# Two-scale attention and two feed-forward layers: the band of pairs 8 to 15 added by VectorE, and half of the transposes moved in one-chunk steps

### What does this kernel compute?

```python
# attention, for each of 32 heads
out_up = np.repeat(sm_attn(q_d, k_d, v_d), 4, axis=2)     # q_d, k_d, v_d: means of 4 positions
mask = np.abs(pos[:, None] - pos[None, :]) < 4
scores = np.where(mask, scale * q @ k.T, -1e9)
out = out_up + softmax(scores) @ v
# first layer
h = x @ w_in
solu = h * softmax(h)
x = ((solu - mean) / sqrt(var + 1e-6) * g_ln) @ w_out
# second layer
h = x @ w_in2
out = (h * cos(h)) @ w_out2
```

### What was edited?

`BANDED` is 8. From pair 8 on, TensorE writes no mask; each score block starts its own region. VectorE adds the bf16 mask to the scores and writes the sum into `pr` in SBUF, then takes the maximum and the difference from there. In steps with one chunk, the second half of the tile's transposes is issued behind the pair's results, and VectorE's and ScalarE's lists follow.

```diff
+BANDED = 2 * FRONT
# ScalarE, steps with a pair and chunks
-                    split_ln(t - 1, 1)
-                    copy_group_out(i)
+                    if len(chunks) == 2:
+                        split_ln(t - 1, 1)
+                        copy_group_out(i)
+                    else:
+                        copy_group_out(i)
+                        split_ln(t - 1, 1)
# VectorE, local_shift
+                if i >= BANDED:
+                    dve.wait_ge(prT_ready, 4 * (i - 1))
+                    nc.vector.tensor_tensor(pr[n][:], scores, band_bf[:].unsqueeze(1).broadcast_to([P, 2, SLOTS, KEYS]),
+                                            ALU.add).then_inc(banded, 1)
+                    dve.wait_ge(banded, i - BANDED + 1)
+                    scores = pr[n][:]
# VectorE, the loop
                 times_hidden(t)
+                if i is not None and len(chunks) == 1:
+                    add_scales(i)
                 if t >= FRONT:
                     split_ln(t - 1, 1)
-                if i is not None and chunks:
+                if i is not None and len(chunks) == 2:
                     add_scales(i)
# TensorE, scores
-                for h in range(2):
+                for h in range(2 if i < BANDED else 0):
                     nc.tensor.matmul(s_ps(i)[:, h, :], ident_bf[:], band_bf[:].rearrange("p s k -> p (s k)"),
                                      start=True, stop=False)
-                                                start=False, stop=(s == SLOTS - 1))
+                                                start=(i >= BANDED), stop=(s == SLOTS - 1 or i >= BANDED))
# TensorE, the loop
-                    if t and chunks:
+                    if len(chunks) == 2:
                         transpose_ln(t - 1, 1)
                     results(i)
-                    if t and not chunks:
+                    if t and len(chunks) < 2:
                         transpose_ln(t - 1, 1)
```

More of the change, by code:

```diff
@@ L310, in two_scale_attention_moe @@
         gscores_ready = sem("gscores_ready")
+        banded = sem("banded")
         max_ready = sem("max_ready")
```

### Where does the old version spend its time?

The page is one execution under the profiler, slowest core; times in us unless marked ns, Lnnn a source line. Parts: engine busy times, 40 slices in busy tenths (PEclk is TensorE's granted clock), DMA queues, the critical chain, the costliest instruction groups (busy, mean ns, idle before and its releaser), DMA issues.

```text
span 691.3 us, 12769 instructions
## 1 busy us (share of the span) xinstructions
PE 679.0 (98%) x4783; PEld 600.2 (87%) x4783; DVE 440.2 (64%) x806; ACT 407.5 (59%) x849; POOL 233.9 (34%) x315
## 2 busy tenths in 40 slices
PE   7999999999999999999999999999999999999998
PEld 4677889889889999999989989889899989898986
DVE  7888964654562324356888888965556676655553
ACT  4669865555564656466666657654445676544444
POOL 6997763553523464501222245600000430000000
PEclk9999999999999999999999999999999999999999
DMA  8962331321100000557544253443222336322202
GB/s 299 321 185 95 117 103 45 110 80 63 38 1 1 1 1 1 183 190 259 191 159 145 108 210 110 157 148 107 107 108 106 123 135 245 123 107 106 107 1 91
DMA packets 18445, 82.77 MB, mean 120 GB/s; under 512 B 1872, under 2 KB 5968, under 8 KB 15056
## 3 DMA queue, kind: packets, MB, share of 16 engines
q1 hardware_dynamic: 18384, 81.96, 33.9%
HBM read 62.56 MB, written 19.40 MB: 119 GB/s over the span
## 4 chain that ended last, share of the span: by engine, by line
PE 94%; DVE 4%; issue 1%; ACT 1%; POOL 1%; POOLq 0%; ACTq 0%
PE ps L1586 28%; PE ps L1563 25%; PE ps L1419 15%; PE ps L1450 15%; PE ps L1434 2%; PE ps L1391 2%; PE ps L1329 1%; PE ps L1377 1%; PE ps L1459 1%; PE ps L1366 1%; PE ps L1351 1%; DVE xT L1123 1%; PE ps L1322 1%; PE ps L1341 1%; DVE turn L1264 1%
## 5 line engine op out<-in xcount | busy, mean ns | idle before, releaser
L1563 PE MATMUL ps<-y_parts,w_parts 128*128 128x384 f32 x1008 | 203.2, 336 | 0.7 <-ACT part L942 0.7
L1563 PEld LDWEIGHTS ps<-y_parts,w_parts 128*128 128x128 f32 x1008 | 180.4, 188 | 15.8 <-ACT part L942 1.1
L1586 PE MATMUL ps<-wo,g_hi 128*128 128x512 f32 x576 | 179.2, 392 | 0.0
L1586 PEld LDWEIGHTS ps<-wo,g_hi 128*128 128x128 f32 x576 | 105.8, 188 | 11.8
L1586 PE MATMUL ps<-wo,g_lo 128*128 128x512 f32 x288 | 114.3, 397 | 0.0
L956 ACT ACTIVATE turn<-h,quarter 128x384 f32<-128x384 f32 x96 | 59.0, 615 | 79.6 <-DVE h L1256 79.3
L1450 PE MATMUL ps<-ln_hi,w_split 128*128 128x384 f32 x384 | 103.2, 339 | 0.0
L1270 DVE TENSOR_TENSOR turn<-h,turn 128x384 f32<-128x384 f32 x96 | 61.7, 643 | 44.0 <-ACT turn L962 44.0
L1256 DVE TENSOR_TENSOR h<-ps,part 128x384 f32<-128x384 f32 x72 | 40.1, 557 | 56.8 <-PE ps L1563 56.6
L1419 PE MATMUL ps<-w_split,x_hi 128*128 128x512 f32 x288 | 73.0, 395 | 0.1
L606 POOL TENSOR_TENSOR y_parts<-xT,y_parts 128x768 fp32r<-128x768 f32 x17 | 32.8, 1947 | 117.5 <-ACT y_parts L831 117.5
(11 more groups left out here) (110 smaller groups left out, 971.1 us busy)
## 6 DMA issues: line engine op xcount, KB each, us to landing
w_parts<-w_kept SPq DMA_DIRECT2D x16, 1792.0 KB, 7.3
w_kept<-w_parts SPq DMA_DIRECT2D x8, 1792.0 KB, 6.7
qk_in<-in_qk SPq DMA_DIRECT2D x16, 586.0 KB, 4.4
vblk<-in_v_blocks SPq DMA_DIRECT2D x16, 384.0 KB, 5.5
v<-in_v_rows SPq DMA_DIRECT2D x16, 288.0 KB
result<-o_sb SPq DMA_DIRECT2D x18, 256.0 KB, 3.8
xT<-in_w_in SPq DMA_DIRECT2D x8, 512.0 KB, 7.8
raw_wo<-in_w_out SPq DMA_DIRECT2D x8, 512.0 KB, 5.9
```

What stands on the lines that cost most here:

```text
L1563: last = nc.tensor.matmul(product_ps(s, k), w[:, m, a, c, :], y_parts[:, n, b, c, :], start=(not adds and c == 0 and m == 0 and n == 0), s ...
L1586: last = nc.tensor.matmul(o_ps(tile), g[n][:, t * P:(t + 1) * P], wo[:, p, w, f, :], start=(first and m == 0), stop=(done and m == 2))
```

### How fast was the old version?

| what | value |
|---|---|
| time, median of 3 runs | 693.52 us (693.43 to 693.62) |
| the profiled execution's own time | 693.08 us |
| its span in the profile | 691.3 us |
| PE busy | 679.0 us, 98% of the span |
| DVE busy | 440.2 us, 64% |
| ACT busy | 407.5 us, 59% |
| POOL busy | 233.9 us, 34% |
| granted TensorE clock, each of 40 slices | 9 (90% or more of full speed) |
| the chain that ended last | PE 94%, DVE 4%, issue 1%, ACT 1%, POOL 1% |
| stretch 90 to 215 us: mask matmuls (L1322) | 14, in 7 steps; waited for DVE L1127 5 times, 1.6 us in all |
| stretch 165 to 190 us: PE, DVE, ACT busy | 24.92, 14.14, 12.56 us of 25.00 |

### What did the forecast say?

The prediction took TensorE to bound the kernel where the change acts. From 693.5 us it subtracted 2.6 us for the masks and 1.8 us for the wait, giving 689.1 us, range 688.1 to 690.6 us.

### Faster or slower?

Change in run time: -0.49%.

The kernel after the change takes 690.14 us (median of 5 runs, 689.34 to 691.25), against 693.61 us before (5 runs, 693.43 to 693.75): 3.5 us less. The ratio is 0.9951, with a 95% interval of 0.9936 to 0.9965. The forecast was 689.1 us with 688.1 to 690.6 us as its range.

A forecast was written before the change was run, and what follows sets the result against it.

The forecast's parts named there:

- TensorE bounds the kernel there, and what leaves its list leaves the time: TensorE, 165 to 190 us: busy 24.92 of 25.00 us; work leaving its list shortens the time if nothing else comes late.
- The masks are worth 2.2 us, or up to 3 us with their fill: On TensorE, eight pairs lose two mask matmuls of 0.27 us: 2.2 us, up to 3 us if their fill goes.
- The wait is worth 0.4 us in each of five steps, 1.6 to 2 us: After one-chunk steps (4, 6, 7, 9, 10), the next scores' 0.4 us wait for VectorE goes: 1.6 to 2 us.
- The work behind the results covers the adds, 1.17 us against 0.94 us: With four transposes behind the results, TensorE has 1.17 us of work before the scores; VectorE's adds release them after 0.94 us.
- VectorE's extra pass stays hidden, with a third to half a microsecond to spare: VectorE gains a pass of about 0.82 us per pair; a third to half a microsecond of slack before TensorE takes probabilities.
- Slower if the probabilities come over 1 us late in each of eight steps: Mask pass, late split and group maximum line up, delaying probabilities: about 695 us; slower by over 0.2% had chance 0.03.

### Why was the prediction right in its direction and mechanism, and a quarter too large in its gain?

The main cause: TensorE is the engine that sets the pace in steps 3 to 10 (steps of the loop, one for each tile), and the change takes work and a wait off its list. Eight pairs of mask matmuls left (0.27 us each, 2.1 to 2.2 us in all), and the wait for VectorE's adds in five one-chunk steps went (about 0.27 us each, 1.35 us in all). TensorE's loop became 3.5 to 3.6 us shorter in two profiles (226.69 us before, 223.10 and 223.20 us after), and the time fell by 3.5 us, from 693.6 to 690.1 us. With the mask moved alone the kernel took 690.9 us, with the transposes moved alone 691.7 us, against 693.4 us for the kernel before in those runs.

- "TensorE bounds the kernel there, and what leaves its list leaves the time": right. The steps shrank by what was taken out, but for the first (step 3), which gained 0.14 to 0.24 us of 0.27 us and then waited for VectorE, and the time after the loop was 393.3 us both times.
- "The masks are worth 2.2 us, or up to 3 us with their fill", taken as 2.6 us in the sum: too large by about 0.4 us. Beside the removed wait the masks were worth 2.1 to 2.2 us of the loop, the forecast's lower figure. In the two-chunk steps the gain was 0.27 to 0.29 us, the duration in the chain of waits and no more. The fill showed only where TensorE had stopped: there the masks and scores of 1.19 us became 0.81 us when the mask alone was moved, 0.38 us for masks of 0.27 us. The forecast counted this fill twice, as its 0.4 us for the wait already held the 0.18 us by which the masks took longer behind the wait (0.45 us for 0.27 us). With only the masks moved the loop lost 2.56 us and with only the transposes moved 1.35 us, 3.9 us together, but with both it lost 3.5 to 3.6 us. The Trainium skill, "TensorE: Matmul & The Clock Gate", section "Back-to-back issue gap", gives N / 2.4 + 2.5 ns as the isolated gap of a single matmul of N columns at full clock, an estimate of 136 ns for 320 columns. By that rule the pair costs 0.27 us; the trace agrees, with 0.27 us for the two where they run without a wait.
- "The wait is worth 0.4 us in each of five steps, 1.6 to 2 us": the wait did go, in exactly those steps, but it was worth 0.26 to 0.29 us, 1.35 us in all. This term missed by as much as the one above, 0.45 us. The wait and its fill were 0.41 us a step as forecast, but the forecast took the transposes at 0.44 us on either side of the results. Behind the results they take 0.59 us, which gives back 0.15 us a step. With the transposes moved alone, the step shrank by the difference. The trace of the kernel before already showed it: in its steps without chunks the transposes stood behind the results and took 0.59 us, and a set of 24 products behind the results took 4.37 us, not 4.17 us:

```profile
162.40 4.37 PE ps L1450 x24
...
175.78 4.17 PE ps L1450 x24
```

- "The work behind the results covers the adds, 1.17 us against 0.94 us": right. That work took 1.32 us (0.59 + 0.73), the adds ended at 181.75 and the scores began at 182.13. It needs both halves of the reordering. With TensorE's list left in its old order the one-chunk steps took 15.14 to 15.19 us, as with the mask alone, and not 14.98 us. With the lists of VectorE and ScalarE left in the old order the adds came behind ScalarE's 0.60 us and VectorE's 0.69 us pass over the late half, the one-chunk steps took 16.5 us and the kernel 697.7 us, slower than the kernel before.
- "VectorE's extra pass stays hidden, with a third to half a microsecond to spare": right. It took 0.81 us and left 0.64 us behind one-chunk steps and 0.87 us behind two-chunk steps, more than forecast, and 0.47 us in step 4. With the pass done twice, the loop became 2.44 us longer, so the room is real and small. The Trainium skill, "VectorE: DVE Perf Modes", section "The TRN2 errata — SBUF-src ops pay a fixed extra latency per instruction", has (N + 151) / 0.96 ns for an fp32 `tensor_tensor` add, an estimate of 0.82 us for 640 elements; the trace agrees, with 0.81 us though one source is PSUM and the other is a 16-bit tensor.
- "Slower if the probabilities come over 1 us late in each of eight steps": did not happen; in the profiles of the changed kernel no step shows TensorE waiting for them, and the steps all shrank.

Together the two terms were forecast as 4.4 us and measured as 3.5 to 3.6 us, and that is nearly all of the 1.0 us between 689.1 and 690.1 us. The remaining 0.1 us is the kernel before, which took 693.6 us where the sum began at 693.5 us.

### What carries over to other kernels?

Where one engine sets the pace without a stop, what leaves its list leaves the time, here to a few hundredths of a microsecond in each two-chunk step, as long as the engine that takes the work over has slack up to the point where its result is wanted. Measure that slack in time at the hand-over, per step and by what the step before left on the list, not by the share of busy time: here VectorE was 65% busy and had 0.47 to 0.87 us. Count a fill behind a wait once, either with the work or with the wait. When a piece of work is moved to cover a wait, move the lists of all engines that serve it, and price the piece anew in its new place, from a row in which it, or its like, already stands there.

### What did the runs show of the hardware that was not expected?

- Refill behind a stop. The same two mask matmuls took 0.27 us in a running sequence and 0.45 us behind a wait; 40 score blocks took 0.74 and 0.81 us. With the mask pass on VectorE done twice, steps that were short of 0.22 us of slack lost 0.32 us or more.
- The same four 128 x 128 transposes took 0.44 us between a stretch of products and the results, and 0.59 us behind the results, in the kernel before and in the changed one. A set of 24 products took 4.17 us, and 4.37 us behind the results. So what stands first behind the results seems to pay 0.15 to 0.2 us, and in the one-chunk steps of before the wait for VectorE hid it. Why is open; no run here isolates it.
- The front part, whose instructions on TensorE are the same in all of these kernels, took between 71.21 and 73.11 us in eight profiles. The longest had a granted clock of 1.2 GHz from 24.5 to 27.5 us, where a set of six group scores took 1.73 us and not the 0.95 us of the kernel before. TensorE had been idle for 0.65 and 0.49 us just ahead of it, but it was idle for as long at the same place in the kernel before, and there the clock stayed at 2.4 GHz; why it fell is open. The others showed full clock in the first 40 us, and still spread to 72.11 us. The loop's own length agreed to 0.1 us between two profiles of the same kernel, so it compares such kernels more finely than the whole time does.
